# One subtraction per scan step, float32 logits and a state sum in PSUM in an attention stage ahead of two expert mixtures

### What does this kernel compute?

```python
mag = np.sqrt(a_re * a_re + a_im * a_im)
scale = np.minimum(mag, 0.999) / (mag + 1e-06)
a_re_n, a_im_n = (a_re * scale, a_im * scale)
for t in range(S):
    new_re = ar * S_re - ai * S_im
    new_im = ar * S_im + ai * S_re
    kv = np.einsum('bhd,bhe->bhde', k[:, :, t], v[:, :, t])
    S_re, S_im = (new_re + kv, new_im)
    y[:, :, t] = np.einsum('bhd,bhde->bhe', q[:, :, t], S_re)
...
logits = x @ w_gate                      # dense mixture, x (3072, 384), 8 experts
P = np.exp(logits - logits.max())
for _ in range(8):
    P /= P.sum(1, keepdims=True) + 1e-09
    P /= P.sum(0, keepdims=True) + 1e-09
    P *= N / E
for e in range(E):
    h = np.maximum(x @ w1[e], 0.0)
    out += P[:, e:e + 1] * (h @ w2[e])
...                                      # then each row goes through its best expert alone
```

### Which lines change?

A scan step from row 4 of each piece on writes both sums with one subtraction of 96 columns: the normalised decays are also stored negated in another buffer, ScalarE writes a turned copy into the ring (`turn`), and the product reads both through one strided view. Rows 0 to 3 of a piece keep two sums. Normalising takes one multiplication over both parts instead of two. The logits are float32 matmuls (3 a unit) instead of 9 float32r ones; ScalarE copies x from PSUM twice (whole and high part), and the low part is computed by VectorE in the dense mixture's first blocks. For units below 17 TensorE adds the old state in PSUM by a matmul with the identity, in place of VectorE's add. VectorE's order is changed, and ScalarE takes the first two pieces' magnitudes together. Its core:

```diff
...
-    T = mem.at("decay", [PT, 2, MID, 2, 2, NCH, PAIRS], F32, RING)
-    flat = T[:, :, :, :, :, :, :].rearrange("p r i t s c g -> p r i t (s c g)")
-
     mags = mem.at("magnitude", [PT, 2, STEPS, LANES], F32, SPARE)
     scls = mem.at("scale", [PT, 2, STEPS, LANES], F32, mem.after)
-    tmp = mem.at("newton", [PT, STEPS, LANES], F32, mem.after)
     prod = mem.at("step_products", [PT, 2, 2, LANES], F32, mem.after)
     wt = mem.at("chunk_decay_products", [PT, 2, 2, (NCH - 1) * PAIRS], F32, mem.after)
-    assert mem.after <= TAIL
+    ROW_SIZE = 2 * LANES
+    assert mem.after + 2 * STEPS * ROW_SIZE * 4 <= TAIL
+    ahead = 2 * STEPS * ROW_SIZE
+    decays = 2 * MID * ROW_SIZE
+    both = mem.at("minus_normalised_and_decay", [PT, 2 * (ahead + decays)], F32, RING - ahead * 4)
+    assert mem.after <= ARENA
+    unit = both[:, 0:ahead].rearrange("p (r i t l) -> p r i t l", r=2, i=STEPS, t=2)
+    T = both[:, ahead:ahead + decays].rearrange("p (r i t s c g) -> p r i t s c g", r=2, i=MID, t=2, s=2, c=NCH)
+    flat = both[:, ahead:ahead + decays].rearrange("p (r i t l) -> p r i t l", r=2, i=MID, t=2)
+
+    def window(p, k):
+        here = (p % 2 * STEPS + k) * ROW_SIZE
+        apart = ahead + (p // NCH % 2 * MID + span(p).start + k) * ROW_SIZE - here
+        return both[:, here:here + 2 * apart].rearrange("p (k x) -> p k x", k=2)[:, :, 0:ROW_SIZE].rearrange(
+            "p k (t l) -> p k t l", t=2)
...
+    sums_state = lambda u: u < UNITS - NCH - 1
+    added_before = lambda u: sum(1 for v in range(u) if v % NCH and passes_on(v) and not sums_state(v))
...
-                    a = flat[:, p // NCH % 2, span(p), n - 3, :]
-                    nc.vector.scalar_tensor_tensor(out=a, in0=a, scalar=-1.0, in1=m, op0=ALU.mult, op1=ALU.mult).then_inc(
-                        normal_ready, 1)
...
-                    last, here = flat[:, r, j - 1, :, :], flat[:, r, j, :, :]
-                    nc.vector.tensor_tensor(prod[:, :, :, :], last.unsqueeze(1).to_broadcast([PT, 2, 2, LANES]),
-                                            here.unsqueeze(2).to_broadcast([PT, 2, 2, LANES]),
-                                            ALU.mult).then_inc(scan_steps, 1)
+                    last = flat[:, r, j - 1, :, :]
+                    if k < PLAIN:
+                        first = last.unsqueeze(1).to_broadcast([PT, 2, 2, LANES])
+                        second = unit[:, p % 2, k, :, :].unsqueeze(2).to_broadcast([PT, 2, 2, LANES])
+                    else:
+                        dve.wait_ge(turned, p + 1)
+                        first = last.unsqueeze(2).to_broadcast([PT, 2, 2, LANES])
+                        second = window(p, k)
+                    nc.vector.tensor_tensor(prod[:, :, :, :], first, second, ALU.mult).then_inc(scan_steps, 1)
 
             def sums(p, k):
                 if p >= UNITS:
@@ -280,8 +298,12 @@
                 if 0 < j < span(p).stop:
                     dve.wait_ge(scan_steps, scans(p, j) + 1)
                     here = flat[:, r, j, :, :]
-                    nc.vector.tensor_tensor(here[:, RE, :], prod[:, 0, RE, :], prod[:, 1, IM, :], ALU.subtract)
-                    last = nc.vector.tensor_tensor(here[:, IM, :], prod[:, 0, IM, :], prod[:, 1, RE, :], ALU.add)
+                    if k < PLAIN:
+                        nc.vector.tensor_tensor(here[:, RE, :], prod[:, 1, IM, :], prod[:, 0, RE, :], ALU.subtract)
+                        last = nc.vector.scalar_tensor_tensor(out=here[:, IM, :], in0=prod[:, 0, IM, :], scalar=-1.0,
+                                                              in1=prod[:, 1, RE, :], op0=ALU.mult, op1=ALU.subtract)
+                    else:
+                        last = nc.vector.tensor_tensor(here, prod[:, 1, :, :], prod[:, 0, :, :], ALU.subtract)
                     last.then_inc(scan_steps, 1)
...
             def add_state(u):
-                if passes_on(u):
+                if passes_on(u) and u % NCH and not sums_state(u):
                     dve.wait_ge(kv_done, kept(u) + 1)
-                    if u % NCH:
-                        dve.wait_ge(state_ready, kept(u))
-                        nc.vector.tensor_tensor(ssum[:, :, :, :], state[:, u % 2, :, :, :], kv, ALU.add).then_inc(
-                            state_read, 1)
+                    nc.vector.tensor_tensor(ssum[:, :, :, :], state[:, u % 2, :, :, :], kv, ALU.add).then_inc(
+                        state_read, 1)
 
             def decay_state(u, t):
                 if passes_on(u):
                     b, c = divmod(u, NCH)
                     source = kv
-                    if c:
+                    if c and not sums_state(u):
                         source = ssum[:, :, :, :]
-                        dve.wait_ge(state_read, kept(u) + 1)
+                        dve.wait_ge(state_read, added_before(u) + 1)
+                    elif t == RE:
+                        dve.wait_ge(kv_done, kept(u) + 1)
                     across = W[:, b % 2, t, c * PAIRS:(c + 1) * PAIRS].unsqueeze(1).unsqueeze(3).to_broadcast([PT, 2, PAIRS, D])
                     dst = (st1, st2)[t]
                     nc.vector.tensor_tensor(dst[:, :, :, :], source, across, ALU.mult).then_inc(state_steps, 1)
-                    if t == IM and not c:
-                        dve.wait_ge(state_steps, 2 * kept(u) + 2)
-                        dve.sem_inc(state_read, 1)
-
-            def new_state(u):
+
+            def new_state(u, part):
                 if passes_on(u):
                     nxt = 1 - u % 2
-                    dve.wait_ge(state_steps, 2 * kept(u) + 2)
-                    nc.vector.tensor_tensor(state[:, nxt, RE, :, :], st1[:, RE, :, :], st2[:, IM, :, :], ALU.subtract)
-                    nc.vector.tensor_tensor(state[:, nxt, IM, :, :], st1[:, IM, :, :], st2[:, RE, :, :],
-                                            ALU.add).then_inc(state_ready, 1)
-
-            def x_low(u):
-                dve.wait_ge(xhi_placed, u + 1)
-                nc.vector.tensor_tensor(lo_of(u), xt, hi_of(u).bitcast(F32), ALU.subtract).then_inc(xlo_placed, 1)
+                    if part == RE:
+                        dve.wait_ge(state_steps, 2 * kept(u) + 2)
+                        nc.vector.tensor_tensor(state[:, nxt, RE, :, :], st1[:, RE, :, :], st2[:, IM, :, :],
+                                                ALU.subtract).then_inc(state_ready, 1)
+                    else:
+                        nc.vector.tensor_tensor(state[:, nxt, IM, :, :], st1[:, IM, :, :], st2[:, RE, :, :],
+                                                ALU.add).then_inc(state_ready, 1)
 
             def first_weights_low(u):
...
-            for n in range(5):
+            for n in range(4):
...
                 product(p, 1)
+                add_squares_of_a(p + 2)
                 sums(p, 1)
...
             for u in range(UNITS):
                 a, p = u + 1, u + NCH + 1
                 product(p, 0)
+                mask(u, 0)
                 sums(p, 0)
+                mask(u, 1)
+                product(p, 1)
                 if p + 1 < UNITS:
                     add_squares_of_a(p + 1)
-                product(p, 1)
-                mask(u, 0)
                 sums(p, 1)
-                mask(u, 1)
                 product(p, 2)
                 sums(p, 2)
                 product(p, 3)
+                invert(a, 0)
                 sums(p, 3)
-                invert(a, 0)
                 product(p, 4)
                 invert(a, 1)
                 sums(p, 4)
+                product(p, 5)
                 divide(a)
-                product(p, 5)
-                add_state(u)
                 sums(p, 5)
                 scale(a, LEFT)
                 scale(a, RIGHT)
                 product(p, 6)
+                add_state(u)
                 decay_state(u, RE)
                 sums(p, 6)
                 decay_state(u, IM)
-                new_state(u)
                 product(p, 7)
-                if u:
-                    x_low(u - 1)
+                new_state(u, RE)
                 sums(p, 7)
+                new_state(u, IM)
+                product(p, 8)
                 normalise(p + 1, 0)
-                product(p, 8)
+                sums(p, 8)
                 normalise(p + 1, 1)
-                sums(p, 8)
+                product(p, 9)
                 normalise(p + 1, 2)
-                product(p, 9)
+                sums(p, 9)
+                product(p, 10)
                 normalise(p + 1, 3)
-                sums(p, 9)
-                normalise(p + 1, 4)
-                product(p, 10)
                 if u + 2 >= UNITS:
                     first_weights_low(u)
                 sums(p, 10)
                 if p < UNITS and p % NCH == NCH - 1:
                     between_chunks(p // NCH)
-            x_low(UNITS - 1)
...
+            def magnitudes(*pieces):
+                parts = []
+                for p in pieces:
+                    n = span(p).stop - span(p).start
```

(135 more changed lines are left out.)

24 lines of the change are left out of this document (7 added, 17 removed).

### Where does the old version spend its time?

The page is one execution under the profiler, slowest core; times in us unless marked ns, Lnnn a source line. Parts: engine busy times, 40 slices in busy tenths (PEclk is TensorE's granted clock), DMA queues, the critical chain, the costliest instruction groups (busy, mean ns, idle before and its releaser), DMA issues. The chain is left out here.

```text
span 2485.6 us, 40527 instructions
## 1 busy us (share of the span) xinstructions
PE 2272.2 (91%) x13790; PEld 2179.3 (88%) x13791; DVE 1121.8 (45%) x2470; ACT 741.8 (30%) x1293; POOL 188.2 (8%) x176
## 2 busy tenths in 40 slices
PE   0387888999999999999999999999999999599998
PEld 0276667899999999999999999999999999488897
DVE  6899997644433333333333333333333332464422
ACT  5576675522111111211212211111121122254432
POOL 0000000011010110100101101001011000022221
PEclk9967777999999999999999999999999999699999
DMA  3021221110000000000000000000000011344210
GB/s 129 22 76 66 76 69 39 36 52 1 25 26 0 26 25 0 25 0 25 25 0 25 25 0 25 0 25 25 0 25 26 0 45 39 108 154 141 85 39 22
DMA packets 44715, 96.78 MB, mean 39 GB/s; under 512 B 4101, under 2 KB 26651, under 8 KB 44640
## 3 DMA queue, kind: packets, MB, share of 16 engines
q1 hardware_dynamic: 40672, 84.97, 10.1%
q0 software_dynamic: 3968, 10.82, 1.3%
HBM read 161.83 MB, written 10.81 MB: 69 GB/s over the span
## 5 line engine op out<-in xcount | busy, mean ns | idle before, releaser
L998 PE MATMUL bank<-x_parts,w_hi 128*128 (+1 forms) x3072 | 783.9, 336 | 0.1
L883 ACT ACTIVATE h_hi<-bank 128x384 fp32r<-128x384 f32 x512 | 250.2, 492 | 1250.8 <-PE bank L998 1250.7
L998 PEld LDWEIGHTS bank<-x_parts,w_hi 128*128 128x128 f32 x3072 | 554.9, 188 | 0.2 <-DVEq L920 0.2
L952 DVE SCALAR_TENSOR_TENSOR h_lo<-bank,h_hi 128x384 fp32r<-128x384 f32 x512 | 284.2, 557 | 577.6 <-ACT h_hi L883 577.6
L998 PE MATMUL bank<-x_parts,w_lo 128*128 (+1 forms) x1536 | 514.1, 335 | 0.0
L1010 PE MATMUL bank<-w_hi,h_hi 128*128 128x384 f32 x1536 | 513.3, 334 | 0.0
L1010 PE MATMUL bank<-w_hi,h_lo 128*128 128x384 f32 x1536 | 513.1, 334 | 0.0
L1010 PE MATMUL bank<-w_lo,h_hi 128*128 128x384 f32 x1536 | 513.0, 334 | 0.0
L972 DVE SCALAR_TENSOR_TENSOR mixed<-bank,gate,mixed 128x384 f32 (+1 forms) x336 | 207.6, 618 | 442.4 <-PE bank L1010 442.4
L998 PEld LDWEIGHTS bank<-x_parts,w_lo 128*128 128x128 f32 x1536 | 289.2, 188 | 0.0
L1010 PEld LDWEIGHTS bank<-w_hi,h_hi 128*128 128x128 f32 x1536 | 288.5, 188 | 0.0
(11 more groups left out here) (197 smaller groups left out, 1949.5 us busy)
## 6 DMA issues: line engine op xcount, KB each, us to landing
routed_w_raw<-in_moe_w SPq DMA_DIRECT2D x64, 1536.0 KB, 6.6
w_raw<-in_moe_w SPq DMA_DIRECT2D x32, 768.0 KB, 6.0
q_k<-in_qk SPq DMA_DIRECT2D x24, 512.0 KB, 3.6
decay<-in_a SPq DMA_DIRECT2D x20, 528.0 KB, 5.0
v_rows<-in_v SPq DMA_DIRECT2D x24, 192.0 KB, 2.3
mixed_rows<-mixed SPq DMA_DIRECT2D x4, 1152.0 KB, 4.6
decay<-in_a SPq DMA_DIRECT2D x4, 432.0 KB, 4.8
routed_x<-mixed_rows,gather_now POOLq DMA_INDIRECT x31, 3.3
```

The lines of the kernel that those rows point to most:

```text
L883: nc.scalar.activation(h_parts[par][0][:, c, :], h_bank[c], ACT.Relu).then_inc(h_hi, 1)
L952: nc.vector.scalar_tensor_tensor(out=h_parts[par][1][:, c, :], in0=h_bank[c], scalar=0.0, in1=h_parts[par][0][:, c, :].bitcast(F32), op0=A ...
L998: last = nc.tensor.matmul(h_bank[c].rearrange("p (u s) -> p u s", u=SUB), w1_parts[half][w][:, k, c * PT:(c + 1) * PT], mem.x[:, bass.ds(b ...
```

### What were the times without the change?

| | |
|---|---|
| time, median of 3 runs | 2481.51 us (2479.84 to 2481.8) |
| profiled execution | 2487.49 us, span 2485.6 us |
| busy in the span | PE 2272.2 us, VectorE (DVE) 1121.8 us, ScalarE (ACT) 741.8 us |
| VectorE busy, 0 to 100 us | 69.67 us |
| ScalarE copy of 128x384 | 490 ns (y_rows, L592) |
| logits (L627), 0 to 460 us | 171 matmuls of 8 columns, 24.1 + 14.7 us |

### What did the forecast say?

Attention was taken as bound by VectorE, counted by distances between starts. Savings of 39 us, less 7 us for ScalarE stalls and 2 us at the dense mixture, left 30 us: 2451 us, range 2436 to 2468.

### Did it help?

Run time went down by 0.62%.

The changed kernel took 2468.79 us (median of 5 runs, 2463.37 to 2473.6) against 2481.41 (2479.84 to 2481.8): ratio 0.9938, 95% interval 0.9924 to 0.9952, 12.6 us faster. The forecast was 30 us, and the time lies 0.8 us above its range. The profiled executions are not the medians: 2487.5 us before (6.1 us over its median) and 2473.6 after (4.8 over). A second set of runs of the same kernel gave 2467.35 against 2483.27, ratio 0.9933 (0.9917 to 0.995).

What follows compares the result with a forecast made beforehand.

Steps and rivals of the forecast that it cites:

- the merged step: Attention's scan on VectorE: one operation of 96 columns saves 0.07 us in each of 160 steps, 11 us.
- the order of the instructions: VectorE in attention: the new order closes four gaps of some 0.12 us a unit, 8 us in 17 units.
- the state's add: VectorE in attention: the add leaves 12 units at 0.46 us each, saving 5.5 us.
- the low part of x: VectorE in attention: it leaves 17 VectorE-bound units at 0.46 us each, saving 8 us.
- the turned copies: ScalarE in attention: they must be there by step 4 of each piece; 7 us taken away for stalls.
- attention's end at 460 us: Attention's length in the prediction, 460 us, in which the work leaving VectorE was taken as the gain.
- its place in the dense mixture: Start of the dense mixture: VectorE first makes a low part, some 1.3 us, more beside the first blocks: 2 us lost.
- Normalising in one operation: VectorE in attention: normalising in one operation gives about 1.5 us.
- the logits at the end: Attention's end: fewer logit matmuls, together with the paired magnitudes, save about 5 us.
- The strongest way that I named to the other side: Loop through ScalarE: 1.3 us added in each of 17 units, with a late dense start, outweighs savings; about 2490 us.

### Why was the prediction right in direction and too large in size?

Forecast were 2451 us, 30 us less than before; measured were 2468.79, 12.6 us less (15.9 in a second set). The main cause of the measured outcome is this: VectorE bounded attention's units 0 to 15, in which a full piece of the scan runs beside each unit. The change took 19.9 us of issue time out of them (262.1 to 242.2), the gaps between dependent instructions stayed (16.1 and 16.7), and 8.5 us came back as waits for ScalarE and TensorE (3.5 to 12.0), so the stretch went from 281.7 to 270.9 us. The waits hang on the merged step: with two sums in every step and no turned copies on ScalarE they were 2.3 us. With 7.4 us less ahead of these units, 1.0 more at attention's end and 3.5 more in the last stage that is the 13.8 us between the two profiled spans.

Two terms of the sum account for the shortfall of 14.1 us in the second set: the order of the instructions (8 us forecast, none measured) and the merged step (4 us net forecast; without it the kernel was 3.5 us faster by the medians). Medians can be off by a few us here, since the runs of one kernel spread over up to 12 us.

After the change VectorE alone no longer sets the stretch. With the state's add put back (5.2 us of issue time) it took 1.2 us more, with the low part of x put back (6.6) 3.1 more, and with two sums everywhere (7.6) 2.4 less: when VectorE gets more to do, its waits shrink. Apart from 7 us for the turned copies, the forecast added its terms up as if each were saved in full.

**What bounds the kernel** was read rightly: distances between starts on VectorE, and not durations, carry the sum. The Trainium skill, "Vector Engine (DVE) Microarchitecture Reference", section 5.2 "Measured stream behaviour on trn2", gives 1.0417 ns a column plus about 75 ns an instruction, measured there on integer streams; the float32 timelines here agree: 0.12 us for 48 columns, 0.17 for 96, 0.47 for 384. The sum put attention's end at 460 us, but the dense mixture's first matmul started at 499.2 us before and 482.0 after; no term of the sum uses the 460.

**The merged step** was priced at 11 us less 7 us of waits. The issue time was right: 0.07 us saved in each of 160 steps, 7.6 us of it in the 16 units. But it was no gain: with two sums in every step and no turned copies the kernel took 2463.8 us against 2467.4. The copies hold ScalarE for 0.84 us a unit, and VectorE's waits were 12.4 us in 16 units with them and 2.3 without: 10.1 us of waits for 7.6 us saved, where the sum had 7 for 11. Ahead of the 16 units the kernel without the merge was 1.7 us quicker too (105.4 against 107.1 us). Of the waits 5.6 were for the copies themselves, 3.8 in one place, where ScalarE sat idle 11.5 us for TensorE with the copies next but a few in its order. Moving them ahead ended these waits, and 2.5 us of them came back at the scores. The rest stands at the scores and the inverse; that it comes from ScalarE's added work in a loop through ScalarE, TensorE and VectorE is argued and not shown.

**The order's gaps** were the term that failed altogether. The forecast was that the new order closes four gaps of 0.12 us a unit, 8 us in all; measured was nothing: with the old order put back the kernel took 2467.5 against 2467.4 us. The gaps did not fall (16.1 us before, 16.7 after, in 16 units). The step that went wrong: I counted gaps that the new order closes and not those that it opens. VectorE's timeline after the change shows both kinds:
```profile
246.48 0.20 DVE L303 SCALAR_TENSOR_TENSOR nus_normalised_and_decay<-step_products 128x48 f32<-128x48 f32 x1
246.71 0.36 DVE L292 TENSOR_TENSOR step_products<-nus_normalised_and_decay 128x192 f32<-128x192 f32 x1
247.10 0.21 DVE L302 TENSOR_TENSOR nus_normalised_and_decay<-step_products 128x48 f32<-128x48 f32 x1
...
249.57 0.25 DVE L306 TENSOR_TENSOR nus_normalised_and_decay<-step_products 128x96 f32<-128x96 f32 x1
249.85 0.36 DVE L292 TENSOR_TENSOR step_products<-nus_normalised_and_decay 128x192 f32<-128x192 f32 x1
250.13 0.68 DVE L343 SCALAR_TENSOR_TENSOR q_k<-q_k,inverse_square 128x512 f32<-128x512 f32 x1
250.73 0.25 DVE L306 TENSOR_TENSOR nus_normalised_and_decay<-step_products 128x96 f32<-128x96 f32 x1
```
Between product and sum at 249.85 an inverse step fills the gap, but the product itself stands 0.28 us behind the sum that it needs, where an independent one would start after 0.17. A scan step has two such places, 22 a unit, and one independent instruction fills one. The change took up to three of these fillers out of a unit (low part of x, the state's add, a second normalisation), so the new order had to close as many gaps as it lost: with the old order put back into the changed kernel the gaps were 20.9 us, and the 16 units took 2.1 us more. This also lowers the gain of what was taken out.

**The low part of x** was priced at 8 us less 2 us for its place in the dense mixture. With it put back into attention alone the kernel took 2471.6 us, 4.3 more by the medians: 6.6 us of issue time in 16 units, of which 3.1 showed. With the whole old path of x it took 2472.4, 5.1 more. Its place in the dense mixture was mis-sized slightly: both first subtractions stand ahead of the maximum of the logits, for which TensorE waits in its order before the first expert, and they take 2.6 us, not 1.3. In the changed kernel:
```profile
477.60 2.62 DVE L965 TENSOR_TENSOR x_parts<-x_whole,x_parts 128x1152 fp32r<-128x1152 f32 x2 [8.33 <-PEq L170]
...
480.14 0.34 DVE L970 TENSOR_REDUCE peak<-gate 128x1 f32<-128x192 f32 x1
...
480.54 0.37 PE L1091 MATMUL bank<-ident,peak 128*1 128x128 f32 x1 [3.65 <-DVE peak L970]
...
481.99 1.01 PE L1056 MATMUL bank<-x_parts,w_hi 128*128 128x384 f32 x2
```
In the kernel before, the same matmul for the maximum waited 1.11 us. The six later subtractions beside the first blocks cost nothing: the dense mixture took 1610.6 us against 1610.7.

**The state's add** agrees in the time: 5.5 us forecast; with the add back on VectorE the kernel took 2472.2 us, 4.9 more. But that this comes from the add is not shown, and the agreement may be luck. Between the two profiled executions 1.2 us lie in the 16 units, where 5.2 us of issue time came back and 3.9 us of waits went, and 5.5 us lie at attention's end, where TensorE met its lower clock level in one more unit (unit 19, mean granted clock 0.63 instead of 1.00).

**Normalising in one operation** was priced at 1.5 us. One operation of 1056 columns (1.17 us) in place of two of 528 (0.62 each) saves 0.07 us a unit, as the sum had it; it was not taken out alone.

**The rest.** Ahead of unit 0 the profile shows 7.4 us less, where the sum had some 5 us with the logits at the end. VectorE's wait for the scale of the second piece is gone (4.84 us before, none after), which fits the pairing of the first two magnitudes; the pairing was not taken out alone. At attention's end the saved logits did not show: in the changed kernel the last unit falls on TensorE's lower clock level, so that the way from its first output matmul to the last logits takes 10.6 us instead of 7.3, which is 3.3 us, and with the 2.6 us of subtractions the way from the first mask of the last unit to the dense mixture grew from 11.2 to 17.2 us. The strongest way that I named to the other side, a loop closed by ScalarE with 1.3 us more in each of 17 units, came in kind, but at 8.5 us of waits and not at more than all savings. Its 2490 us did not follow from its own terms either: 17 times 1.3 us are 22 us, less than the 39 us saved.

**Open**: why the last stage takes about 378 to 379 us in eight profiles since the change and 375.7 in the one before; the old logits do not bring 375.7 back (378.5), and only one profile of the kernel before exists. Also why the kernel with its turned copies earlier, 3.7 us shorter in 16 units, is no faster in six runs: its one profile shows 5 to 10 us more at attention's end, with TensorE at the lower level. Its six runs have mean granted clocks of 0.958 to 0.961, those of the changed kernel's second set 0.955 to 0.967, its three fastest at 0.965 and above; what lowers the clock is not shown.

### What carries over to other kernels?

Price a removed instruction by its distance to the next start, and then ask what it filled: next to a dependent pair it also hid part of a gap. Before reordering for gaps, count the places between dependent instructions and the independent instructions that there are to fill them; if every filler is already in a gap, a new order only moves the gaps. And when work is moved from the bounding engine to another that feeds it, read how far ahead that engine stands at each point of its order: here 23 us more busy time on an engine that was 71% busy came with 8.5 us of waits, against 19.9 us of issue time saved on the other. Savings on an engine add up only while it alone sets the pace: here the state's add and the low part of x, each put back alone, changed that stretch by less than half of their issue time.

### What did the runs show of the hardware?

Two dependent neighbours on VectorE cost about 0.12 us more than independent ones, behind a product of 192 columns (0.39 instead of 0.27) and behind a sum (0.23 instead of 0.12 for 48 columns, 0.28 instead of 0.17 for 96). Behind the second sum of 48 the kernel before also shows 0.31 to the next product, 13 times in 16 units against 19 times at 0.23 or 0.24; why is not shown.

TensorE changed between two levels in the same program at other places from run to run: four matmuls of 96 columns with their weights took 0.65 or 1.13 us, and one kernel's times spread over 12 us (2461.84 to 2473.99); its VectorE-bound stretch was within 0.4 us in the two profiled executions, which took 2473.60 and 2468.97 us. The last unit ahead of the dense mixture ran at the lower level in both profiles of the changed kernel and at the upper one before. The Trainium skill, "TensorE: Matmul & The Clock Gate", Part 1 on the clock gate, says that one kernel shows different numbers of slow matmuls at its start from run to run. The runs here agree in kind, in the middle of a kernel: the stretch from unit 17's mask to unit 18's had a mean granted clock of 0.59 in one profile and 0.89 in the next.
